# One closing of a routing limit dealt over three tiles of the first expert stage, the list totals ahead of the flag

**Profile.** How to read it: one execution, slowest core, us unless ns; L and a number is a source line. 1 busy time by engine, 2 the same in 40 slices (tenths; PEclk the granted TensorE clock), 3 DMA queues, 4 the chain that set the end, 5 groups by cost and what they waited for, 6 DMA issues and landing times.

```text
span 1317.9 us, 30003 instructions
## 1 busy us (share of the span) xinstructions
PE 1258.0 (95%) x10016; PEld 1164.9 (88%) x10017; DVE 737.3 (56%) x2028; ACT 336.5 (26%) x846; POOL 512.0 (39%) x531
## 2 busy tenths in 40 slices
PE   8997889899899899999999999999999999999996
PEld 5666888688888789899999889999999999999996
DVE  6947888776757876655445446343334433344332
ACT  1025010222232233323333322222222222222221
POOL 0000013154646646465565624313442343445411
PEclk9999555599999999999999998999999999999998
DMA  8828242032121222222322222211322131322110
GB/s 331 258 70 276 83 161 66 13 115 76 55 88 41 77 68 73 69 76 73 98 64 94 72 74 64 90 40 41 110 76 76 37 110 45 105 74 71 48 41 20
DMA packets 64279, 115.93 MB, mean 88 GB/s; under 512 B 7736, under 2 KB 47681, under 8 KB 64064
## 3 DMA queue, kind: packets, MB, share of 16 engines
q1 hardware_dynamic: 40688, 72.41, 16.6%
q0 software_dynamic: 11808, 31.03, 7.2%
q10 hardware_dynamic: 11696, 11.36, 3.1%
HBM read 81.62 MB, written 34.45 MB: 88 GB/s over the span
## 4 chain that ended last, share of the span: by engine, by line
PE 83%; DVE 11%; DMA 2%; issue 2%; ACT 1%; POOL 0%; SPq 0%; DVEq 0%; POOLq 0%; ACTq 0%
PE bank L1152 23%; PE bank L1154 23%; PE bank L1153 23%; PE bank L958 4%; PE bank L1028 2%; DVE arena L1775 2%; PE bank L1011 2%; PE bank L1303 1%; DMA arena<-in_x_rev 1%; PE bank L1164 1%; PE bank L1083 1%; PE bank L980 1%; DVE hT_low L2068 1%; DVE arena L1769 0%; DVE best L1766 0%
## 5 line engine op out<-in xcount | busy, mean ns | idle before, releaser
L1152 PE MATMUL bank<-weights_high,hT_high 128*128 (+2 forms) x1328 | 388.9, 293 | 0.0
L1154 PE MATMUL bank<-weights_high,hT_low 128*128 (+2 forms) x1328 | 379.2, 286 | 0.0
L1153 PE MATMUL bank<-weights_low,hT_high 128*128 (+2 forms) x1328 | 378.9, 285 | 0.0
L1152 PE MATMUL bank<-xT_high,weights_high 128*128 128x256 f32 (+2 forms) x1072 | 334.1, 312 | 5.1 <-DVE xT_low L2061 4.2
L1154 PE MATMUL bank<-xT_high,weights_low 128*128 128x256 f32 (+2 forms) x1072 | 330.4, 308 | 0.0
L1153 PE MATMUL bank<-xT_low,weights_high 128*128 128x256 f32 (+2 forms) x1072 | 329.9, 308 | 0.0
L1152 PEld LDWEIGHTS bank<-weights_high,hT_high 128*128 128x128 f32 x1328 | 251.4, 189 | 0.2
L1154 PEld LDWEIGHTS bank<-weights_high,hT_low 128*128 128x128 f32 x1328 | 251.2, 189 | 0.0
L1153 PEld LDWEIGHTS bank<-weights_low,hT_high 128*128 128x128 f32 x1328 | 250.7, 189 | 0.0
L1152 PEld LDWEIGHTS bank<-xT_high,weights_high 128*128 128x128 f32 x1072 | 204.0, 190 | 19.3 <-DVE xT_low L2061 5.0
L1154 PEld LDWEIGHTS bank<-xT_high,weights_low 128*128 128x128 f32 x1072 | 203.4, 190 | 11.3
(11 more groups left out here) (279 smaller groups left out, 1373.6 us busy)
## 6 DMA issues: line engine op xcount, KB each, us to landing
arena<-middle ACTq DMA_DIRECT2D x43, 258.0 KB
spectrum<-arena SPq DMA_DIRECT2D x39, 256.0 KB, 3.1
arena<-in_w2a_t SPq DMA_DIRECT2D x8, 1024.0 KB, 5.1
raw<-in_w1a SPq DMA_DIRECT2D x8, 1024.0 KB, 5.2
raw<-in_w2a SPq DMA_DIRECT2D x8, 1024.0 KB, 5.7
raw<-in_w1b SPq DMA_DIRECT2D x8, 1024.0 KB, 5.2
raw<-in_w2b SPq DMA_DIRECT2D x8, 1024.0 KB, 5.7
arena<-in_x SPq DMA_DIRECT2D x4, 768.0 KB, 4.4
```

The source lines that it names most:

```text
L1152: pe.matmul(out_, a[0], b[0], start=start, stop=False)
L1153: pe.matmul(out_, a[0], b[1], start=False, stop=False)
L1154: return pe.matmul(out_, a[1], b[0], start=False, stop=stop)
```

**Timings so far.**

- time, median of 3 runs: 1321.06 us (1319.55 to 1322.83)
- profiled execution: time / span: 1319.75 / 1317.9 us
- PE (TensorE) busy: 1258.0 us, 95%
- PEld (weight loads): 1164.9 us, 88%
- DVE (VectorE): 737.3 us, 56%
- POOL (GpSimd): 512.0 us, 39%
- ACT (ScalarE): 336.5 us, 26%
- mean granted TensorE clock: 0.94

**Reference program.**

```python
N, D, E, F = (9984, 256, 8, 1024)
x = np.fft.fft(np.fft.fft(x, axis=1), axis=2).real.reshape(N, D)

# first layer: capacity cap = N // E = 1248
logits = x @ w_gate
for idx in np.argsort(-logits.flatten()):
    tok, e = idx // E, idx % E
    if assigned[tok] >= 0 or counts[e] >= cap: continue
    assigned[tok] = e; counts[e] += 1
for e in range(E):
    out[assigned == e] = np.maximum(x[assigned == e] @ w1[e], 0) @ w2[e]

# second layer: e_idx = argmax, no capacity, gate = softmax weight * sigmoid(x @ w_output_gate)
out[e_idx == e] = gate_w * eom * (np.maximum(x @ w1[e], 0) @ w2[e])
```

**Modification.** At a closing tile n (10 and 22) only the subtraction and the shutting of full experts stay, and the reopening of `left_open` where a further phase follows (not at 22). The naming of each token's best open expert moves to tile n+1, the slots and (for phase 5) the expert's number to tile n+2. The numbers of the last two experts and the flag move from tiles 22 and 24 to tile 25, ahead of what stood there; the totals of the lists stay at tile 24.

```diff
--- before.py
+++ after.py
@@ -2007,23 +2007,28 @@
                         counted_new(link, ph)
                     subtract(link)
                     shut(link, open_log)
-                    reopen(link)
+                    if ph + 1 < E - 1:
+                        reopen(link)
+                if n - 1 in CLOSE_AT:
                     name(link, open_log)
+                if n - 2 in CLOSE_AT:
                     slots(link)
-                    expert_of(link, ph)
-                    if G == FINAL_AT:
-                        expert_of(link, E - 1)
+                    if CLOSE_AT[n - 2] + 1 < E - 1:
+                        expert_of(link, CLOSE_AT[n - 2])
                 if n == HOT_LAST_AT:
                     link(dve.tensor_scalar(new_b[:, 0:NT1], taken[:, 0:NT1], 0.0, None, ALU.is_gt))
                     dve.tensor_tensor(hot8[:], hot8[:], each_e(new_b), ALU.mult).then_inc(s_new, 1)
                 if n in FIRST_COMPARE_AT:
                     ph, c = FIRST_COMPARE_AT[n]
                     compare(ph, 0, c, c + 1)
-                if n == PLACES_AT:
+                if n == PLACES_AT + 1:
+                    for slot in range(E - 2, E):
+                        expert_of(link, slot)
                     dve.tensor_scalar(surs[:, E:2 * E], alone[:], 1.0, None, ALU.not_equal)
                     link(dve.tensor_tensor(surs[:, 0:E], cnt[:], left[:], ALU.subtract))
                     link(dve.tensor_reduce(move[:], surs, AX.X, ALU.max))
                     dve.tensor_scalar(flag[:], move[:], 0.0, None, ALU.is_gt).then_inc(s_flag, 1)
+                if n == PLACES_AT:
                     dve.wait_ge(s_given, E)
                     link(dve.tensor_tensor(A, A, hot8[:].rearrange("p j e -> p e j"), ALU.add))
                     running(link)
```

**Forecast.** TensorE, busy 95% of the span, was taken to bound the kernel; gains of 5.0 us (tile 22), 2 us (tile 10) and 0 (tiles 24 and 25) summed to 7 us, giving 1314.1 us, range 1310.8 to 1317.6.

**Outcome.** The kernel needs nearly the same time, 0.4% less.

| | before | after |
|---|---|---|
| time, median of 8 runs each | 1320.81 us (1319.48 to 1322.83) | 1316.11 us (1314.39 to 1317.65) |
| profiled execution: time / span | 1319.75 / 1317.9 us | 1314.58 / 1312.8 us |
| PE busy | 1258.0 us (95%) | 1255.3 us (96%) |

The changed kernel is faster: ratio 0.996, 95% interval 0.9948 to 0.9971, which is 5.3 us (3.8 to 6.9) of 1320.81. The ratio is taken over all executions of both kernels, so it need not be that of the two medians, which differ by 4.7 us. Both closings are dealt out in the changed kernel, the one at tile 10 and the one at tile 22.

The account below looks back on a forecast made before the run.

Parts of the forecast that it names:

- Tile 22: At the closing of the limit, TensorE's 3.32 us stall and about 1.7 us of low clock go: gain 5.0 us.
- Tile 10: Work only dealt on; TensorE waits for the group's last split until 361.6, hidden products start earlier: gain 2 us.
- Tile 24: At the 1.49 us wait for list totals, the flag's 1.6 us moves behind, the slots' 0.4 us ahead: gain 1.2 us.
- Tile 25: Flag and two expert numbers, about 3 us, against VectorE's 1.95 us slack before the next hidden split: gives back 1.2 us.

**Why the prediction was right, and where its terms were off.**

**The main cause.** The kernel became 5.3 us faster (3.8 to 6.9) because TensorE no longer stands at the end of tile 23. Before, VectorE did the whole closing of the limit at tile 22, then the split of xT (the transposed tokens, parted into high and low) that the next hidden products need, so TensorE stood for 3.32 us and then ran at 1.2 GHz for some microseconds (the granted clock read 0.89, 0.50 and 0.75 in three windows of 2 us). With tile 22 alone dealt out, the flag at tile 25 and tile 10 left as it was, the kernel took 1316.53 us against 1320.49 us; with tile 10 alone dealt out it took 1320.26 us.

**Tile 22: right, and almost to the number.** The prediction said that the split would start where the reopening had started, ahead of TensorE's need, so that the 3.32 us stall and about 1.7 us of low clock would both go: 5.0 us. Both steps are in the trace. The distances here and below are counted between starts of one matmul that TensorE issues once behind each group of tiles. From the one behind tile 19 the reopening had started after 11.59 us, and in the changed kernel the split starts after 11.55 us. From there to the one behind the hidden products of tile 23 the changed kernel is 4.89 us shorter. Two other kernels with the same code there, one with tile 10 as before and one with the flag at tile 45, were 4.87 and 4.82 us shorter. That the low clock belongs to the stall was shown by filling both old stalls with matmuls of no use: VectorE was as late as before, the granted clock stayed at 1.00, and the segment of tiles 20 to 23 was 1.71 us shorter; the whole kernel was 2.1 us faster (0.7 to 3.6).

Part of the earlier start comes from the reopening, which is gone at tile 22 and not moved. In the kernel before:

```profile
428.22 0.80 DVE L1766 TENSOR_REDUCE best<-arena 128x78 f32<-128x624 f32 x1
...
432.31 0.41 DVE L2061 TENSOR_TENSOR xT_low<-bank,xT_high 128x256 fp32r<-128x256 f32 x1
```

The split moved from 432.31 to where 427.04 was, and 1.18 us of this (427.04 to 428.22) are the reopening. By these rows (an estimate) a split behind a kept reopening would end at 428.63, still ahead of TensorE's need at 429.46, so that dealing the work out would have been enough; no run left the reopening in.

**Tile 10: the wait was foreseen, and the sum did not charge the clock's fall behind it.** The prediction saw that dealing the work to tiles 11 and 12 leaves all of it ahead of the group's last split, so that a wait of about 3 us would open behind tile 13; it is 3.11 us. It then said that the clock would fall behind this wait as before, yet took the whole 2 us of earlier start as gain, without the time that this fall would cost. By its own premise (a fall costs 1.7 us) the gain was some 0.3 us. What happened: in the profiled execution of the changed kernel the clock stayed at 1.00 and the gain was 1.81 us; with tile 10 alone dealt, and with the flag moved to tile 45, the same code stood 3.10 and 3.11 us in the same place, the clock fell to 0.50, and the segment was only 0.31 and 0.32 us shorter than before. So this term is 1.8 or 0.3 us, by the execution, and the 2 us forecast for every execution were too much. The Trainium skill, in "TensorE: Matmul & The Clock Gate", section "What's actually happening", says that the activity window behind the gate runs freely, so that one kernel counts different numbers of slow matmuls at its start from run to run. These three profiles agree with such a difference from run to run, here in the middle of a kernel: same code, same wait, 1.5 us apart. No run tests that the window's phase is the reason.

**Tile 24: the term was mis-sized.** The prediction took the flag's four operations at their traced 1.6 us and set the slots' two at 0.4 us in their place, a gain of 1.2 us on the wait for the list totals. The wait went from 1.49 only to 1.39 us. The first small operation behind the split takes 1.21 us in both kernels, though it is another one, and ends with the GpSimd operation that runs beside it. First the kernel before, then the changed one (timeline, start and duration in us):

```profile
449.05 1.28 POOL L726 TENSOR_TENSOR weights_low<-raw,weights_high 128x512 fp32r<-128x512 f32 x1 [0.18 <-DVE place_i L2123]
449.15 1.21 DVE L2023 TENSOR_SCALAR arena<-alone 128x8 f32<-128x8 f32 x1
```

```profile
443.02 1.28 POOL L726 TENSOR_TENSOR weights_low<-raw,weights_high 128x512 fp32r<-128x512 f32 x1 [0.18 <-DVE place_i L2128]
443.12 1.21 DVE L1858 TENSOR_SCALAR opens<-left 128x8 f32<-128x8 f32 x1
```

449.15 + 1.21 is 450.36 against GpSimd's end at 450.33, and 443.12 + 1.21 is 444.33 against 444.30. L1858 has a median of 0.17 us over its seven executions in the kernel before. Over 1 us of the "1.6 us of the flag" was therefore most likely not the flag's work but GpSimd's place in time, and it stayed when the flag left. No run took GpSimd's operation away, so this is read from the two traces and not tested. The Trainium skill's page "SBUF — State Buffer", section "Who interferes with whom", has it that VectorE and GpSimd share one pair of ports as an exclusive lock, and that against a VectorE operation in a 2-port mode, which a `tensor_scalar` can enter, the later of the two waits out the earlier one's whole instruction; the two traces agree with it, with VectorE the later by 0.10 us in both.

**Tile 25: the loss was foreseen, at twice its size.** The prediction let the flag and two experts' numbers eat VectorE's slack of 1.95 us ahead of the next hidden split and put tiles 24 and 25 at zero together, a loss of 1.2 us against the gain of 1.2. The segment of tiles 24 to 27 came out 0.55 us longer than before, with a wait of 0.26 us for that split: since the gain at tile 24 was only 0.1 us, the loss of some 0.65 us was half of what was set against it, and still the larger of the two. With this block moved to tile 45 the slack was back (1.94 us) and the segment 0.66 us shorter than the changed kernel's, with no cost that shows where the block now stood (322.57 against 322.50 us for the rest of the stage).

**The sum.** Forecast 7 us (2 at tile 10, 5 at tile 22, 0 at tiles 24 and 25). The profiled execution shows 1.8, 4.9, and a loss of 0.6, which is 6.1 us in the stage, and it was one without a clock fall behind tile 13; with one, 1.5 us less are left. It was the second fastest of the eight. The medians differ by 4.7 us. The time forecast, 1314.1 us, lies 2 us under the measured 1316.11 us. By the segments the missing part is the clock behind tile 13, which fell in two of the three profiles with this code, and the terms of tiles 24 and 25, not the tile that carries the change; how many of the unprofiled executions had the fall is not known.

**What to carry to other kernels.**

When work on an engine beside the bottleneck is dealt over several steps, look at the last thing that the bottleneck waits for: if it still stands behind all of the work (tile 10, 3.46 us before and 3.11 us after), the stall only moves and shrinks a little; if enough of the work passes behind it or is dropped (tile 22), the stall of 3.32 us goes whole. A stall of TensorE of some 3 us costs more than its length, here 1.5 to 1.7 us more where the clock falls, so charge the fall to each wait that a plan leaves open as well as crediting it to each that it removes. Before taking a small operation's traced time as what its removal gives, see whether it ends with an instruction of another engine; if so, the next one may pay it, as 1.21 us were paid here in both kernels.

**What the runs showed of the hardware that was not expected.**

Behind a stand of 3.11 us TensorE's granted clock stayed at 1.00 in one execution and fell to 0.50 in another with a stand of 3.11 us and in a third with one of 3.10 us, in identical code. Behind the whole stall at tile 10 it read 0.62 and 0.53 in the kernel before and 0.50 for three windows of 2 us with tile 10 put back in the changed kernel, a difference of 1.2 us for the same code (31.90 against 30.71 us). Such falls are part of the spread of some 3 us between executions of one kernel, also ahead of the stage. The code before the first group of the table is the same in all six kernels, yet three profiled executions have a stretch of low clock at about 267 to 272 us and three have none. One of those without (the kernel before) and one with it (flag at tile 45):

```profile
268.00:270.00 2.00, 2.00 (x10) 1.63 (x10) 2.00 (x3) 0.74 (x2) 1.44 (x1) 1.00 0.24 66
```

```profile
268.00:270.00 2.00, 2.00 (x6) 1.62 (x5) 2.00 (x3) 0.00 (x0) 1.70 (x2) 0.50 0.30 96
```

The three without it reach the matmul that stands behind tile 9 at 345.02, 345.08 and 345.60 us, the three with it at 346.68, 347.30 and 347.41 us. What makes an execution fall there was not tested.
